# Casts, sums and row additions of a second layer moved between engines and runs, and attention scores set one position later

## What was changed

Input 11 to 14's high parts, and four low parts of VectorE, move into the first run of the new super block; VectorE has nine low parts and GpSimd six. The sums of the first super block are issued in pieces between the low parts of the weights. The input load of the next super block is issued one run later. For the last pair, VectorE makes the low parts of three of the six hidden tiles and adds the output rows straight from the PSUM bank, and TensorE runs eight matmuls whose result is unused before the last rows. Scores and outputs of attention units come one position later in the first block of layer one (positions below 33).

```diff
+LAST_FILLERS = 8
+PARTS_DVE = (0, 2, 4, 6, 8, 10, 11, 12, 13)
+PARTS_POOL = tuple(n for n in range(RANK) if n not in PARTS_DVE)
+ND, NG = len(PARTS_DVE), len(PARTS_POOL)
...
+        def begun(at, later):
+            return begins.get(at - later - 1) if at - later - 1 < 3 * NF - 3 else begins.get(at - later)
+
         def scores_at(at):
-            return begins.get(at - 1)
+            return begun(at, 1)
         def outputs_at(at):
-            return begins.get(at - 2)
+            return begun(at, 2)
...
+        def ends_super(p):
+            return p % TRIPLES == TRIPLES - 1 and p < PAIRS2 - 1
...
-                if T % (2 * TRIPLES) == 0 and b + 1 < NSB:
+                if T % (2 * TRIPLES) == 1 and b + 1 < NSB:
                     load_input(b + 1)
...
# GpSimd: sums of the first super block, in pieces
-            input_sums(0)
+            input_sums(0, 0, 4)
             part_lo(NPREP + 7)
+            input_sums(0, 4, 6)
             input_part_lo(0, 1)
             part_lo(NPREP + 8)
+            input_sums(0, 6, 7)
             input_part_lo(0, 3)
             input_part_lo(0, 5)
+            input_sums(0, 7, 8)
             part_lo(NPREP + 9)
+            input_sums(0, 8, 9)
             input_part_lo(0, 7)
+            input_part_lo(0, 9)
+            input_sums(0, 9, 11)
             part_lo(NPREP + 10)
-            input_part_lo(0, 9)
-            input_part_lo(0, 11)
+            input_part_lo(0, 14)
             part_lo(NPREP + 11)
-            input_part_lo(0, 13)
...
# GpSimd, pairs (if ends: input_part_lo(b, 1), 3 | hidden_lo2 1 | 5, 7 | rows 3 |
# hidden_lo2 0 | 9 | rows 4 | hidden_lo2 3, 2 | rows 5 | hidden_lo2 4, 5 | 14);
# hidden_lo2 of 0, 2, 4 is not done for the last pair
-                if ends:
-                    input_part_lo(b, 11)
-                hidden_lo2(p, 4)
+                if p < PAIRS2 - 1:
+                    hidden_lo2(p, 4)
                 hidden_lo2(p, 5)
                 if ends:
-                    input_part_lo(b, 13)
+                    input_part_lo(b, 14)
...
# ScalarE, pairs: inputs 0 to 10 stay in the value run, 11 to 14 go to the next gate run
                 copy_up(T, 1, 2, 3, 0, -2)
+                if begins_super:
+                    input_part_hi(b, 11)
                 copy_up(T, 2, 1, 4, 0, -1)
                 copy_up(T, 3, 5, 5, 0, 0)
                 copy_up(T, 4, 3, 6, 2, 1)
+                if begins_super:
+                    input_part_hi(b, 12)
                 copy_up(T, 5, 2, 8, 0, 2)
+                if begins_super:
+                    input_part_hi(b, 13)
+                    input_part_hi(b, 14)
...
# VectorE, pairs: low parts 0, 2, 4, 6, 8 in the value run, 10 to 13 in the next gate run
+                copy_first(T)
+                if begins_super:
+                    input_part_lo(b, 10)
...
+            def hidden_lo_last(u):
+                p = PAIRS2 - 1
+                dve.wait_ge(hhi2_done, 6 * p + out_place(u))
+                dve.tensor_tensor(h_part(p, u, 1), sig[:, u, :], h_part(p, u, 0).bitcast(f32),
+                                  ALU.subtract).then_inc(hlo_last, 1)
+            def add_rows_last(c):
+                q = PAIRS2 - 1
+                dve.wait_ge(rows_done, CB2 * q + c + 1)
+                dve.wait_ge(rows_added, 2 * CB2 * NSB + (NSB - 1) * CB2 - CB2 + c + 1)
+                dve.tensor_tensor(o_acc[:, c, :], rows_bank[c % 2][:, 0:DM], o_acc[:, c, :], ALU.add).then_inc(rows_last, 1)
...
+            for u in (0, 2, 4):
+                hidden_lo_last(u)
+            for c in range(CB2):
+                add_rows_last(c)
...
# TensorE
+            pe.wait_ge(hid2_done, 6 * (PAIRS2 - 1) + out_place(0))
+            for _ in range(LAST_FILLERS):
+                pe.matmul(up[0][:, 0:J2], w_rows[:, 0, 0, 0:P], h_part(PAIRS2 - 2, 0, 0), start=True, stop=True,
+                          skip_group_check=True)
             for c in range(CB2):
                 down_rows(PAIRS2 - 1, c)
```

More of the change, by code:

```diff
@@ L204, in fused_attention_ffn @@
         rows_added = sem("rows_added")
+        hlo_last = sem("hlo_last")
+        rows_last = sem("rows_last")
         pairs_done = sem("pairs_done")
@@ L428, in load_input @@
                     sp.wait_ge(xp_hi, RANK * b)
-                    sp.wait_ge(xp_lo_dve, 8 * b)
-                    sp.wait_ge(xp_lo_pool, 7 * b)
+                    sp.wait_ge(xp_lo_dve, ND * b)
+                    sp.wait_ge(xp_lo_pool, NG * b)
                 sp.dma_start(dec[:, 0:KC * SB2].rearrange("p (k t) -> p k t", k=KC),
@@ L444, in store_out @@
             def store_out(b, c):
-                sp.wait_ge(rows_added, 3 * CB2 * b + 2 * CB2 + c + 1)
+                if b < NSB - 1:
+                    sp.wait_ge(rows_added, 3 * CB2 * b + 2 * CB2 + c + 1)
+                else:
+                    sp.wait_ge(rows_last, c + 1)
                 t0 = SB2 * b + P * c
@@ L637, in part_lo, with input_sums @@
                                        ALU.subtract).then_inc(prep_lo, 1)
-            def input_sums(b):
+            def input_sums(b, start, stop):
                 x, s = x_blocks, sum_tiles
                 before = len(SUMS) * b
-                def total(n, first, second, op, done=0):
+                sums = ((0, x[:, 2, :], x[:, 4, :], ALU.add, 0),
+                        (3, x[:, 1, :], x[:, 3, :], ALU.subtract, 0),
+                        (5, s[0], x[:, 5, :], ALU.subtract, 1),
+                        (2, s[2], x[:, 3, :], ALU.subtract, 3),
+                        (6, x[:, 0, :], s[1], ALU.subtract, 2),
+                        (4, s[4], x[:, 2, :], ALU.subtract, 5),
+                        (7, x[:, 5, :], x[:, 4, :], ALU.subtract, 0),
+                        (9, x[:, 1, :], x[:, 0, :], ALU.subtract, 0),
+                        (11, x[:, 0, :], x[:, 5, :], ALU.add, 0),
+                        (13, x[:, 1, :], x[:, 5, :], ALU.add, 0),
+                        (14, x[:, 0, :], x[:, 4, :], ALU.add, 0))
+                if start == 0:
+                    pool.wait_ge(x_in, 16 * (b + 1))
+                    if b == 0:
+                        pool.wait_ge(tested, 5)
+                        pool.wait_ge(y1_stored, 16 * (NB1 - 1))
+                        pool.wait_ge(unit_done, UNITS)
+                        pool.wait_ge(state_done, updates_before(UNITS))
+                        pool.wait_ge(y_done, NC)
+                        pool.wait_ge(xs_turned, NC)
+                    else:
+                        pool.wait_ge(xp_lo_dve, ND * b)
+                        pool.wait_ge(xp_lo_pool, NG * b)
+                        pool.wait_ge(xp_hi, RANK * b)
+                for n, first, second, op, done in sums[start:stop]:
                     if done:
@@ L646, in total @@
                     pool.tensor_tensor(s[SUMS.index(n)], first, second, op).then_inc(x_sums, 1)
[L648 to L670, removed]
             def input_part_lo(b, n):
@@ L737, in _ @@
             part_lo(NPREP + 6)
-            input_sums(0)
+            input_sums(0, 0, 4)
             part_lo(NPREP + 7)
+            input_sums(0, 4, 6)
             input_part_lo(0, 1)
             part_lo(NPREP + 8)
+            input_sums(0, 6, 7)
             input_part_lo(0, 3)
             input_part_lo(0, 5)
+            input_sums(0, 7, 8)
             part_lo(NPREP + 9)
+            input_sums(0, 8, 9)
             input_part_lo(0, 7)
+            input_part_lo(0, 9)
+            input_sums(0, 9, 11)
             part_lo(NPREP + 10)
-            input_part_lo(0, 9)
-            input_part_lo(0, 11)
+            input_part_lo(0, 14)
             part_lo(NPREP + 11)
-            input_part_lo(0, 13)
-            for p in range(PAIRS2 + 1):
-                ends = p % TRIPLES == TRIPLES - 1
-                b = p // TRIPLES + 1
+            for p in range(PAIRS2):
+                ends, b = ends_super(p), (p + 1) // TRIPLES
                 add_rows(p - 1, 0)
@@ L756, in _ @@
                 add_rows(p - 1, 2)
[L757 to L763, removed]
+                if p % TRIPLES == 1 and p // TRIPLES + 1 < NSB:
+                    input_sums(p // TRIPLES + 1, 0, len(SUMS))
                 if ends:
                     input_part_lo(b, 1)
+                    input_part_lo(b, 3)
                 hidden_lo2(p, 1)
-                add_rows(p - 1, 3)
-                if ends:
-                    input_part_lo(b, 3)
-                hidden_lo2(p, 0)
                 if ends:
                     input_part_lo(b, 5)
-                add_rows(p - 1, 4)
-                if ends:
                     input_part_lo(b, 7)
-                hidden_lo2(p, 3)
+                add_rows(p - 1, 3)
+                if p < PAIRS2 - 1:
+                    hidden_lo2(p, 0)
                 if ends:
                     input_part_lo(b, 9)
-                hidden_lo2(p, 2)
+                add_rows(p - 1, 4)
+                hidden_lo2(p, 3)
+                if p < PAIRS2 - 1:
+                    hidden_lo2(p, 2)
```

(112 more changed lines are left out.)

## What the kernel has to compute

```python
# attention, per batch and head; the states are 48 x 48
for t in range(S):
    cur = einsum('bhd,bhe->bhde', u[None] * kt, vt)
    y[:, :, t] = einsum('bhd,bhde->bhe', rt, state + cur)
    state = w[None, :, :, None] * state + einsum('bhd,bhe->bhde', kt, vt)
# layer one: x is 3072 x 384, d_ff 1536
xn = x / sqrt(mean(x * x) + 1e-6) * rms_g
g = xn @ w_gate
x = (g * sigmoid(g) * (xn @ w_val)) @ w_out
# layer two, with its own weights
out = (sigmoid(x @ w_gate) * (x @ w_val)) @ w_out
```

## The kernel as it stood

| | |
|---|---|
| median of 3 runs | 1074.41 us (1073.86 to 1076.24) |
| profiled execution | 1075.92 us, span 1074.1 us, mean granted clock 0.988 |
| TensorE matmul busy | 1037.1 us, 97% of the span |
| VectorE, ScalarE, GpSimd busy | 605.3, 512.6, 541.6 us |

### One profiled run, no edit

How to read it: one execution, slowest core, us unless ns; L and a number is a source line. 1 busy time by engine, 2 the same in 40 slices (tenths; PEclk the granted TensorE clock), 3 DMA queues, 4 the chain that set the end, 5 groups by cost and what they waited for, 6 DMA issues and landing times. The chain is left out here.

```text
span 1074.1 us, 17894 instructions
## 1 busy us (share of the span) xinstructions
PE 1037.1 (97%) x6010; PEld 968.2 (90%) x6010; DVE 605.3 (56%) x1179; ACT 512.6 (48%) x1244; POOL 541.6 (50%) x646
## 2 busy tenths in 40 slices
PE   8989999999999999999999899998999899989996
PEld 7878999999888888888888688998999899989996
DVE  4678355664565544555444436557555755575562
ACT  3444343343433333333323326667666766676663
POOL 5456264766665455544305504447644674473345
PEclk9999999999999999999999899999999999999998
DMA  6444122333322222312122278554755475546521
GB/s 156 107 122 100 38 84 58 125 91 88 118 65 85 86 84 76 100 71 72 45 89 96 84 274 310 153 157 133 250 152 158 132 239 160 153 127 205 152 85 47
DMA packets 129889, 132.30 MB, mean 123 GB/s; under 512 B 80129, under 2 KB 100098, under 8 KB 129282
## 3 DMA queue, kind: packets, MB, share of 16 engines
q1 hardware_dynamic: 129794, 131.10, 40.7%
HBM read 101.19 MB, written 29.88 MB: 122 GB/s over the span
## 5 line engine op out<-in xcount | busy, mean ns | idle before, releaser
L1469 PE MATMUL acc<-xh,arena 128*128 128x512 f32 (+2 forms) x756 | 171.2, 371 | 4.9 <-DVE xh L1155 4.8
L1428 PE MATMUL ps_g<-xh,arena 128*128 128x512 f32 (+2 forms) x756 | 169.6, 368 | 0.1
L1428 PE MATMUL ps_v<-xh,arena 128*128 128x512 f32 (+2 forms) x756 | 168.7, 367 | 0.0
L681 POOL TENSOR_TENSOR xh<-stage,xh 128x384 fp32r<-128x384 f32 x96 | 96.8, 1024 | 137.1 <-ACT xh L896 135.9
L1469 PEld LDWEIGHTS acc<-xh,arena 128*128 128x128 f32 x756 | 129.9, 190 | 21.6 <-DVE xh L1155 6.1
L1428 PEld LDWEIGHTS ps_g<-xh,arena 128*128 128x128 f32 x756 | 129.7, 189 | 16.0 <-DVE xh L1134 0.3
L1428 PEld LDWEIGHTS ps_v<-xh,arena 128*128 128x128 f32 x756 | 128.9, 189 | 15.3
L805 ACT COPY dec<-ps_t 64x128 f32<-64x128 f32 x182 | 47.1, 259 | 166.0 <-PE ps_t L1381 164.9
L691 POOL TENSOR_TENSOR raw<-raw 128x384 f32<-128x384 f32 x72 | 73.9, 1026 | 84.2 <-ACT raw L912 84.2
L836 ACT CAST xh<-hid 128x512 fp32r<-128x512 f32 (+2 forms) x84 | 47.0, 559 | 131.7 <-DVE hid L1150 130.6
L1511 PE MATMUL acc<-arena,xh 128*128 128x384 f32 x288 | 97.0, 337 | 3.1 <-POOL xh L681 3.1
(11 more groups left out here) (214 smaller groups left out, 2483.3 us busy)
## 6 DMA issues: line engine op xcount, KB each, us to landing
arena<-w_parts SPq DMA_DIRECT2D x160, 384.0 KB, 3.4
w_parts<-xh SPq DMA_DIRECT2D x24, 512.0 KB, 2.7
raw<-in_r SPq DMA_DIRECT2D x24, 192.0 KB, 2.8
raw<-in_k SPq DMA_DIRECT2D x24, 192.0 KB, 3.5
raw<-in_v SPq DMA_DIRECT2D x24, 192.0 KB, 3.5
w_down<-xh SPq DMA_DIRECT2D x12, 384.0 KB, 2.6
dec<-y SPq DMA_DIRECT2D x4, 1152.0 KB, 8.2
arena<-w_down SPq DMA_DIRECT2D x4, 1152.0 KB, 5.4
```

The lines of the kernel that those rows point to most:

```text
L681: pool.tensor_tensor(h_part(p, u, 1), sig[:, u, :], h_part(p, u, 0).bitcast(f32), ALU.subtract).then_inc(hlo2_done, 1)
L1428: last = pe.matmul(out_ap, lhs, rhs, start=(done == 0), stop=(done == total - 1))
L1469: last = pe.matmul(acc[m][:, 0:tokens(n)], x, z, start=(f == 0 and e == 0), stop=(f == NF - 1 and e == 2))
```

## Expected

The prediction took TensorE, busy 97% of the span, to bound the kernel. Its terms, 7.1 + 10 + 4.3 + 2.5 = 23.9 us saved, gave 1050.5 us, between 1046 and 1059 us.

## Timing with the edit

New time over old: 0.9836, so faster.

The changed kernel takes 1057.15 us (median of 4 runs, 1056.44 to 1058.12) against 1074.62 us before it: 0.9836 of the time, 95% interval 0.9819 to 0.9853, 17.5 us less. The profiled execution took 1058.12 us, its span is 1056.2 us, its mean granted clock 0.993.

What follows compares the result with a forecast made beforehand.

Steps and rivals of the forecast that it cites:

- Seams of layer two: Between super blocks: casts over two runs clear VectorE's way; 13.5 us at three seams, 3.5 left for GpSimd, gain 10 us.
- The named wait for VectorE's copy: At the seams between super blocks: VectorE's copy ends TensorE's longest wait, three times; no separate size given.
- The fear that GpSimd would hold the output rows: At the seams: GpSimd keeps six parts and may now hold the output rows; 3.5 us left for it.
- Turn from layer one to two: At the down product: low part after four sums, not eleven, removes TensorE's 4.28 us idle and slow matmuls, 7.1 us.
- Last pair: At the end: 3.1 us low-part wait halves, fillers hold the clock (1.8 us), direct add saves about 1 us; 4.3 us.
- First block: In layer one's first block: scores two positions behind give back most of 2.7 us waiting for ScalarE, say 2.5 us.
- The way to slower: Moved casts and GpSimd's low parts contend, first runs wait longer, clock drops again: 1077 us; chance of slower 0.02.

## Looking back

### Why the prediction was right, and where its terms were off

The forecast was 1050.5 us, range 1046 to 1059, from four terms summing to 23.9 us; measured were 1057.15 us, 17.5 us less than before. The direction and the places were right. In the two profiles, 17.9 us apart, the sum was 6.0 us too large: 4.3 us of that is the last pair, 2.1 us the turn between the layers.

**Seams of layer two (forecast 10 us, measured 11.2): the mechanism right, and the main cause of the gain.** A seam is where one super block ends and the next begins. Before the change the two runs at the three seams took 16.6 us over ordinary ones, after it 5.5. The forecast put this down to VectorE's low parts standing in the way of its own additions and first copy. With ScalarE's four casts put back into the run that ends a super block, and VectorE's four low parts left in the next, the kernel took 1056.97 us and each seam 0.2 us more; with both put back it took 1068.83 us. The gain is the low parts taken out of VectorE's way. Both numbers behind the 10 us were low, 13.5 us lost before and 3.5 us left after, and that their errors nearly cancel is luck. The named wait for VectorE's copy was half of it: 4.4 us, beside 4.6 us for VectorE's hidden values. The fear that GpSimd would hold the output rows came true in small: 0.4 us a seam.

**Turn from layer one to two (forecast 7.1, measured 5.0): mechanism right, size too large.** The stall came from eleven sums ahead of a low part whose store ScalarE waited for: with the sums at one place again ScalarE waited 5.49 us and TensorE 4.28, and 4.0 of the 5.0 us were lost again. The forecast took the whole loss as gained. But the down product now waits up to 0.6 us at a time: after the change 2.2 us of small delays are left, against 7.2 us lost before it (the starts of the groups there, less 2.04 us each). At the longest of them VectorE's low part of the hidden values, for which TensorE waits, took 1.50 us beside a sum on GpSimd, and 0.69 us a little later, without one:

```profile
604.04 1.33 POOL L686 TENSOR_TENSOR raw<-dec 128x384 f32<-128x384 f32 x1
604.42 1.50 DVE L1160 TENSOR_TENSOR xh<-hid,xh 128x512 fp32r<-128x512 f32 x1
...
614.65 0.69 DVE L1160 TENSOR_TENSOR xh<-hid,xh 128x512 fp32r<-128x512 f32 x1 [0.69 <-ACT xh L849]
```

In the last pair and the first block the same sign was shown to be the cause; no run holds GpSimd here, so that it is the cause of the 2.2 us is not shown.

**Last pair (forecast 4.3, measured 0.0): the step that failed.** The forecast priced VectorE's three low parts as if VectorE were alone and took the wait to halve, it let fillers hold the clock, and it gave the direct addition 1 us, a size that no row of before shows. In the changed kernel the three low parts took 3.09 us, since GpSimd added rows and made its own low part at the same time; TensorE ran 1.4 us of fillers, idled 2.10 us more, began the last rows 0.4 us later than before the change, counted from the start of the run, and still ran 20 matmuls in 5 us at a granted clock of 0.66. The direct addition did end 0.60 us after the last matmul instead of 1.58 (first the kernel before, then the changed one):

```profile
1068.58 0.34 PE L1513 MATMUL acc<-arena,xh 128*128 128x384 f32 x1
1069.51 0.99 POOL L691 TENSOR_TENSOR raw<-raw 128x384 f32<-128x384 f32 x1 [0.56 <-ACT raw L912]
...
1051.08 0.34 PE L1541 MATMUL acc<-arena,xh 128*128 128x384 f32 x1
1051.45 0.56 DVE L1221 TENSOR_TENSOR raw<-acc,raw 128x384 f32<-128x384 f32 x1 [1.01 <-PE acc L1541]
```

But from there to the end it was 4.2 us instead of 3.6, and 3.8 to 4.8 us in the six kernels made from the changed one, so only 0.4 us is seen of it here. With GpSimd's last addition and low part held until VectorE was through, VectorE's three took 0.55 us each, the idle time was 0.49 us, the clock stayed at 1.00, the stretch from the last run to the end was 29.0 instead of 32.1 us and the kernel took 1053.0 us. So the term was there. Two engines working from SBUF at once ate 1.5 us of it; another 1.6 us is the clock, which fell in this profile and stayed up in three others with the same last pair.

**First block (forecast 2.5, measured 1.9): near in sum by luck.** The scores' waits for ScalarE fell from 2.7 us to none, as forecast, and other short waits shrank. But the new order brought VectorE's scaling of an attention chunk beside a 2.62 us split of weights on GpSimd: 3.03 us instead of 0.62, then a 3.1 us wait of TensorE and a granted clock of 0.72 from 56 to 62 us. With the split held until the scaling was done the first block took 60.8 instead of 64.3 us, 5.4 us less than before the change and over twice the forecast; with the scores put back, 66.3.

**The way to slower** that was named, contention of the moved casts with GpSimd, did not outweigh anything at the seams. Contention of the two engines cost the forecast elsewhere: at the last rows and in the first block.

### What to carry to other kernels

Price a VectorE operation whose inputs are both in SBUF with what GpSimd does in the same microseconds: here 0.55 us alone, 1.34 us beside it. Look for the sign in the trace from before the change: one line of VectorE with two very different durations, and GpSimd busy in the long ones. Where the two engines share work to end a wait, one semaphore that lets the critical engine go first can be worth more than the sharing: 1.5 us at the end, 3.1 where the clock fell as well, and 3.5 us in the first block. At a seam that looks overloaded on three engines, move the work of the one whose instruction order stands before the waiting matmul; ScalarE's could stay here for 0.2 us a seam.

### What the runs showed of the hardware

VectorE and GpSimd delay each other by whole instructions: a scaling of 0.62 us took 3.03 us beside a GpSimd subtraction of 2.62 us that started 0.01 us earlier, and GpSimd's own 1.02 us in the last pair became 1.16 and 1.30 us, while VectorE's operations with one input in PSUM stayed at 0.55 to 0.57 us beside GpSimd in the last pair. Two inputs in SBUF are not the only case: a multiplication of one SBUF tensor by a column, 0.28 us in the median, took 1.87 us beside the same split once GpSimd was held in the first block. The Trainium skill, page "SBUF — State Buffer", section "Who interferes with whom", says that a VectorE instruction with two SBUF inputs contends with a GpSimd instruction that reads SBUF, and that the one that comes second is blocked until the first is through. The traces agree: the scaling ended 0.41 us after GpSimd's subtraction, and in the last pair two of VectorE's three low parts ended 0.42 us after the GpSimd operation that ran when they began.

Fillers did not hold the clock for certain. Six profiles have the same code at the end, 1.4 us of fillers and then a wait of 2.1 us; in three the granted clock over the last rows was 1.00, and their 54 matmuls took 9.7 us, in three it was 0.85, and they took 11.2 us. With 0.49 us of idle time it was 1.00, in one profile, which proves little beside the three. The runs do not show what decides it, and none leaves the fillers out.
